# Sliding-window attention with fp32 score products and column-tiled value products, ahead of two MLPs

**Profile.** One profiled execution on the slowest core, in us unless ns is written; L12 is line 12 of the kernel. 1 busy time (PEld: TensorE's weight loads), 2 busy tenths in 40 slices (PEclk: granted clock), 3 DMA queues, 4 the chain that ended last, 5 costly groups with the idle time before them and its releaser, 6 DMA issues.

```text
span 635.0 us, 8748 instructions
## 1 busy us (share of the span) xinstructions
PE 625.8 (99%) x3225; PEld 524.5 (83%) x3225; DVE 383.6 (60%) x744; ACT 325.6 (51%) x593; POOL 176.4 (28%) x189
## 2 busy tenths in 40 slices
PE   8899999999999999999999999999999999999997
PEld 8798889888888888888888888888888888888886
DVE  4565665899997999888999855444332222322222
ACT  5776877688876777666776632222122222222211
POOL 8999961223200000000001478885200000000000
PEclk9999999999999999999999999999999999999999
DMA  7445623111110000000000133331010000010001
GB/s 205 144 142 158 183 78 86 32 51 50 52 33 1 1 1 2 0 1 0 2 0 6 47 83 100 99 99 34 1 66 1 1 0 1 3 64 0 2 0 67
DMA packets 27739, 30.08 MB, mean 47 GB/s; under 512 B 14640, under 2 KB 15152, under 8 KB 27696
## 3 DMA queue, kind: packets, MB, share of 16 engines
q1 hardware_dynamic: 27696, 29.52, 15.8%
HBM read 26.36 MB, written 3.15 MB: 46 GB/s over the span
## 4 chain that ended last, share of the span: by engine, by line
PE 95%; POOL 1%; issue 1%; DVE 1%; DMA 1%; ACT 1%; SPq 0%; POOLq 0%; DVEq 0%
PE ps L556 41%; PE ps L574 21%; PE ps L596 21%; PE ps L496 5%; PE ps L472 3%; PE ps L447 2%; PE ps L523 1%; DMA k_raw<-in_k_f_dram 1%; POOL k_lo L358 0%; POOL vs_f L384 0%; PE ps L515 0%; SPq L292 0%; ACT p_sb L658 0%; DVE x_lo L901 0%; POOL q_lo L367 0%
## 5 line engine op out<-in xcount | busy, mean ns | idle before, releaser
L556 PE MATMUL ps<-x_hi,wi_lo 128*128 128x512 f32 x384 | 150.1, 391 | 0.0
L556 PE MATMUL ps<-x_hi,wi_hi 128*128 128x512 f32 x384 | 150.0, 391 | 0.0
L556 PE MATMUL ps<-x_lo,wi_hi 128*128 128x512 f32 x384 | 149.4, 389 | 0.0
L958 DVE TENSOR_TENSOR g_lo<-pv,g_hi 128x512 fp32r<-128x512 f32 x48 | 36.3, 756 | 172.1 <-ACT g_hi L785 172.1
L785 ACT ACTIVATE g_hi<-pv 128x512 fp32r<-128x512 f32 x48 | 30.4, 633 | 198.3 <-PE ps L596 190.4
L574 PE MATMUL ps<-g_hi,wo 128*128 128x512 f32 x384 | 126.7, 391 | 0.0
L596 PE MATMUL ps<-wo,g_hi 128*128 128x512 f32 x384 | 126.0, 390 | 0.0
L556 PEld LDWEIGHTS ps<-x_lo,wi_hi 128*128 128x128 f32 x384 | 72.5, 189 | 15.3
L574 PEld LDWEIGHTS ps<-g_hi,wo 128*128 128x128 f32 x384 | 72.1, 188 | 15.6 <-issue 0.7
L596 PEld LDWEIGHTS ps<-wo,g_hi 128*128 128x128 f32 x384 | 72.1, 188 | 15.1
L556 PEld LDWEIGHTS ps<-x_hi,wi_lo 128*128 128x128 f32 x384 | 72.1, 188 | 15.0
(11 more groups left out here) (81 smaller groups left out, 879.8 us busy)
## 6 DMA issues: line engine op xcount, KB each, us to landing
raw<-in_w_in_dram SPq DMA_DIRECT2D x32, 256.0 KB, 3.1
raw<-in_w_out_dram SPq DMA_DIRECT2D x32, 256.0 KB, 2.7
v_sb<-in_v_t_dram SPq DMA_DIRECT2D x12, 256.0 KB, 3.5
out_dram<-raw SPq DMA_DIRECT2D x12, 256.0 KB, 2.3
k_raw<-in_k_f_dram SPq DMA_DIRECT2D x11, 264.0 KB, 4.7
q_raw<-in_q_f_dram SPq DMA_DIRECT2D x11, 256.0 KB, 4.8
k_raw<-in_k_f_dram SPq DMA_DIRECT2D x2, 132.0 KB, 2.3
q_raw<-in_q_f_dram SPq DMA_DIRECT2D x2, 128.0 KB, 2.2
```

What stands on the lines that cost most here:

```text
L556: last = nc.tensor.matmul(ps[:, bank, :], wt[:, f, w], xt[:, d, t], start=(k == 0), stop=(k == 3 * KT - 1))
L958: nc.vector.tensor_tensor(g_lo[:, n % 2, :], pv[:, n % 2, :], fl(g_hi[:, n % 2, :]), ALU.subtract).then_inc(glo2_done, 1)
```

**Timings so far.**

| what | value |
|---|---|
| median of 3 runs | 637.0 us (636.55 to 637.96) |
| the profiled execution's own time | 636.67 us |
| its span in the trace | 635.0 us |
| PE busy (TensorE, products) | 625.8 us, 99% |
| PEld busy (TensorE, weight loads) | 524.5 us, 83% |
| DVE busy (VectorE) | 383.6 us, 60% |
| ACT busy (ScalarE) | 325.6 us, 51% |
| POOL busy (GpSimd) | 176.4 us, 28% |

**Task.**

```python
# q, k, v: (2, 8, 768, 64) fp32; n_sink = 4, window = 128
scores = (q @ k.T) / sqrt(64)
keep = (pos_k < n_sink) | ((pos_q - pos_k >= 0) & (pos_q - pos_k < window))
scores = where(keep, scores, -1e9)
a = exp(scores - max(scores)); a = a / (sum(a) + 1e-9)
x = a @ v                               # laid out as (1536 tokens, 512)
h = x @ moe_w_in                        # 512 -> 2048
P = a0 + a1*h + a2*h**2 + a3*h**3
Q = 1 + |b0|*|h| + |b1|*h**2
x = (P / (Q + 1e-6)) @ moe_w_out        # 2048 -> 512
h = maximum(x @ moe2_w_in, 0)
out = (h * h) @ moe2_w_out              # fp32, (1536, 512)
```

**Modification.** Loaded q and k go straight to TensorE: one fp32 product per head takes the place of three fp32r products, and the splits on GpSimd (and, for the first block, on ScalarE and VectorE) are gone with their tiles. The rings hold four k blocks and three q blocks. A value product is cut in two, one for each half of the output rows (64 stationary columns each, on one half of the array's columns), and moves only the head's own 65 columns. Transposes and value products of a pair come one step (two pairs) later against its scores than before. The sink products go first into their bank and the value products accumulate on them; the copy of the transposed sink probabilities moves from ScalarE to VectorE. The transposes of x have a bank that they share with value outputs instead of one shared with the probabilities' transposes. Five output-weight tiles instead of two are split during the attention, and the products that only keep TensorE busy at the start are fewer. The diff, cut to its core:

```diff
@@ -48,10 +48,9 @@
     MASKED = -1.0e30
     Q_ONE = 1.0 + 1e-6
     PAIRS_ALL = NB * PAIRS
-    LOADS = 2
-    KB = 3
+    KB = 4
     SLOTS = PAIRS_ALL + 7
-    QB = 2
+    QB = 3
     PB = 2
     PTB = 4
     SR = HEADS * NS
@@ -78,12 +77,9 @@
         idle = sb("idle", [128, 256], f32r)
 
         att = ExitStack()
-        q_raw = sb("q_raw", [128, LOADS, PAIRS, BLK], scope=att)
-        k_raw = sb("k_raw", [128, LOADS, PAIRS, SEG], scope=att)
-        q_hi = sb("q_hi", [128, QB, PAIRS, BLK], f32r, scope=att)
-        q_lo = sb("q_lo", [128, QB, PAIRS, BLK], f32r, scope=att)
-        k_hi = sb("k_hi", [128, KB, PAIRS, SEG], f32r, scope=att)
-        v_sb = sb("v_sb", [128, KB, HEADS + 1, VD], scope=att)
+        k_sb = sb("k_sb", [128, KB, PAIRS, SEG], scope=att)
+        q_sb = sb("q_sb", [128, QB, PAIRS, BLK], scope=att)
+        v_sb = sb("v_sb", [128, KB, HEADS, VD], scope=att)
 
         vs_raw = sb("vs_raw", [3 * SR, BATCH, VD], scope=att)
...
@@ -107,7 +102,7 @@
         g_hi = sb("g_hi", [128, 2, CH], f32r)
         g_lo = sb("g_lo", [128, 2, CH], f32r)
         wo = sb("wo", [128, FT, 2, DM], f32r)
-        FREE = 2
+        FREE = 5
         AHEAD = 2
 
         def wo_hi(f):
...
+        X_BANK = 3
         O_BANK, O_RING = 2, 2
 
         H_BANK, H_RING = 4, 4
...
@@ -232,13 +225,13 @@
         FAR = [i for i in range(NB) if i % NT >= 2]
 
 
-        X_SLOTS = [PAIRS * (i + 2) for i in range(NB)]
+        X_SLOTS = [PAIRS * (i + 2) + 2 for i in range(NB)]
 
 
         t_order = []
         for s in range(0, SLOTS, 2):
-            i, g = divmod(s, PAIRS)
-            for p in (s - 2, s - 1):
+            i, g = divmod(s - 2, PAIRS)
+            for p in (s - 4, s - 3):
                 if 0 <= p < PAIRS_ALL:
                     t_order.append(("p", p))
             if g == 0 and i - 1 in FAR:
@@ -248,7 +241,7 @@
 
         T_PLACE, T_LAST = {}, {}
         for kind, k in t_order:
-            bank = {"p": k % 2, "s": 0, "x": 1}[kind]
+            bank = {"p": T_BANKS[k % 2], "s": O_BANK, "x": X_BANK}[kind]
             T_PLACE[kind, k] = bank, T_LAST.get(bank)
             T_LAST[bank] = kind, k
...
@@ -264,14 +257,12 @@
         @block.sync
         def _(sp):
             def load_qk(i):
-                if i == LOADS:
-                    sp.wait_ge(first_split, 4)
-                elif i > LOADS:
-                    sp.wait_ge(k_split, i - LOADS)
-                sp.dma_start(k_raw[:, i % LOADS], k_f[i]).then_inc(k_in[i % LOADS], 16)
-                if i > LOADS:
-                    sp.wait_ge(q_split, i - LOADS)
-                sp.dma_start(q_raw[:, i % LOADS], q_f[i]).then_inc(q_in[i % LOADS], 16)
+                if i >= KB:
+                    sp.wait_ge(scored, PAIRS * (i - KB + 2))
+                sp.dma_start(k_sb[:, i % KB], k_f[i]).then_inc(k_in[i % KB], 16)
+                if i >= QB:
+                    sp.wait_ge(scored, PAIRS * (i - QB + 1))
+                sp.dma_start(q_sb[:, i % QB], q_f[i]).then_inc(q_in[i % QB], 16)
 
             def load_v(i):
...
 
-            def split_k(i):
-                u = i % KB
-                pool.wait_ge(k_in[i % LOADS], loaded(i))
-                if i >= KB:
-                    pool.wait_ge(scored, PAIRS * (i - KB + 2))
-                nc.gpsimd.tensor_scalar(k_hi[:, u], k_raw[:, i % LOADS], 1.0, 0.0, ALU.mult, ALU.add).then_inc(k_cast, 1)
-                pool.wait_ge(k_cast, i)
-                nc.gpsimd.tensor_tensor(k_lo[:, u], k_raw[:, i % LOADS], fl(k_hi[:, u]), ALU.subtract).then_inc(k_split, 1)
-
-            def split_q(i):
-                u = i % QB
-                pool.wait_ge(q_in[i % LOADS], loaded(i))
-                if i >= QB:
-                    pool.wait_ge(scored, PAIRS * (i - QB + 1))
...
@@ -395,8 +369,6 @@
                 n = w_tile(m, f)
                 pool.wait_ge(raw_in[n % RAWS], 16 * (n // RAWS + 1))
                 if m == 1 and f == FREE:
-                    pool.wait_ge(scored, PAIRS_ALL)
-                if m == 1 and f == FREE + 1:
                     pool.wait_ge(xa_lo, NB)
                 if m == 1 and f > FREE:
...
@@ -434,18 +404,17 @@
                 blocks, slots, _ = window(i)
                 cols = BLK if len(slots) == 1 else SEG
                 if i == 0 and g % 2 == 0:
-                    pe.wait_ge(first_split, 2 + g)
+                    pe.wait_ge(first_in[g], 16)
+                    pe.wait_ge(first_in[g + 1], 16)
                 if i > 0 and g == 0:
-                    pe.wait_ge(k_split, i)
-                    pe.wait_ge(q_split, i)
+                    pe.wait_ge(k_in[i % KB], loaded(i, KB))
+                    pe.wait_ge(q_in[i % QB], loaded(i, QB))
                 if 2 * p + 1 >= S_RING:
                     pe.wait_ge(masked, 2 * p + 2 - S_RING)
-                for n, (qq, kk) in enumerate(((q_hi, k_hi), (q_lo, k_hi), (q_hi, k_lo))):
-                    for a in range(2):
-                        rows = slice(D * a, D * (a + 1))
-                        bank = s_bank(2 * p + a)
-                        last = nc.tensor.matmul(ps[:, bank, 0:len(slots) * cols].rearrange("p (j k) -> p j k", k=cols),
-                                                qq[rows, i % QB, g, :], kk[rows, blocks, g, 0:cols], start=(n == 0), stop=(n == 2))
+                for a in range(2):
+                    rows = slice(D * a, D * (a + 1))
+                    last = nc.tensor.matmul(ps[:, s_bank(2 * p + a), 0:len(slots) * cols].rearrange("p (j k) -> p j k", k=cols),
+                                            q_sb[rows, i % QB, g, :], k_sb[rows, blocks, g, 0:cols], start=True, stop=True)
                 last.then_inc(scored, 1)
 
             def t_read(kind, k):
...
@@ -486,35 +453,42 @@
                         pe.wait_ge(zeros_ready, 1)
                 if half >= O_RING and p % 2 == 0:
                     pe.wait_ge(xn_ready, half - O_RING + 1)
+                if bank == X_BANK and p % 2 == 0 and i >= 1:
+                    t_read("x", i - 1)
                 for a in range(2):
                     h = 2 * g + a
                     c = (h % 4) * VD
                     for j, slot in enumerate(slots):
                         end = i not in FAR and h % 4 == 3 and j == len(slots) - 1
 
-                        own_and_spare = flat[:, bank * CH + c:bank * CH + c + 2 * (4 * VD - c)].rearrange("p (j k) -> p j k", j=2)[:, :, 0:D + 1]
-                        last = nc.tensor.matmul(own_and_spare, pt_sb[:, p % PTB, a, j, :], v_sb[:, slot, h:h + 2, 0:D + 1],
-                                                start=(h % 4 == 0 and j == 0), stop=end, skip_group_check=True)
+                        for t in range(2):
+
+                            rows = slice(64 * t, 64 * (t + 1))
+                            last = nc.tensor.matmul(ps[rows, bank, c:c + D + 1], pt_sb[:, p % PTB, a, j, rows], v_sb[:, slot, h, 0:D + 1],
+                                                    start=(i not in FAR and h % 4 == 0 and j == 0), stop=end, skip_group_check=True)
                 last.then_inc(pv_done, 1)
 
             def turn_sinks(k):
                 pe.wait_ge(ps_ready, k + 1)
+                pe.wait_ge(xn_ready, 2 * (FAR[k] - 1) + 1)
                 bank = t_bank("s", k)
                 if k >= 1:
                     pe.wait_ge(pst_ready, k)
                 nc.tensor.transpose(ps[0:3 * SR, bank, 0:BLK], fl(p_cat[:]).rearrange("p a n -> p (a n)"),
                                     ident[:]).then_inc(ps_turned, 1)
 
-            def weigh_sinks(k):
-                pe.wait_ge(pst_ready, k + 1)
-                if k == 0:
-                    pe.wait_ge(vs_split, 1)
+            def weigh_sinks(k, u):
                 i = FAR[k]
-                for u in range(2):
-                    bank = O_BANK + (2 * i + u) % O_RING
-                    nc.tensor.matmul(ps[:, bank, 0:4 * VD], pst_sb[:],
-                                     vs_sb[:, i // NT, 4 * u:4 * u + 4, :].rearrange("p h d -> p (h d)"),
-                                     start=False, stop=True, skip_group_check=True).then_inc(o_done, 1)
+                bank = O_BANK + (2 * i + u) % O_RING
+                if u == 0:
+                    pe.wait_ge(pst_ready, k + 1)
+                    if k == 0:
+                        pe.wait_ge(vs_split, 1)
+                else:
+                    t_read("x", i - 1)
+                nc.tensor.matmul(ps[:, bank, 0:4 * VD], pst_sb[:],
+                                 vs_sb[:, i // NT, 4 * u:4 * u + 4, :].rearrange("p h d -> p (h d)"),
+                                 start=True, stop=False, skip_group_check=True).then_inc(o_done, 1)
 
             def turn_x(i):
...
@@ -563,9 +537,9 @@
                 if c == 0:
                     pe.wait_ge(w_lo, w_tile(1, f) + 1)
                 pe.wait_ge(glo_done, n + 1)
-                if n == 0:
-                    pe.wait_ge(xa_lo, NB)
                 for j in range(KT):
+                    if n == 0 and j == X_BANK:
```

(182 more changed lines are left out.)

**After the run.** New time over old: 0.987, so faster.

| kernel | median, us | ratio to the kernel before (95% interval) |
|---|---|---|
| before | 637.29 (636.55 to 637.96, 4 runs) | |
| changed | 630.09 (625.12 to 630.72, 4 runs) | 0.987 (0.9844 to 0.9895) |

The changed kernel is 1.3% faster (the interval runs from 1.1% to 1.6%). Its profiled execution took 629.69 us, with a span of 628.0 us against 635.0.

The account below looks back on a forecast made before the run. The prediction took TensorE, busy for 19.68 of 20 us, to bound the kernel where the change acts. From 637 us it took 9 us for the steps and 4 to 5 us at the start: 623.5 us, range 613 to 634.

Parts of the forecast that it names:

- TensorE sets the pace: Steady part of attention, 40 to 60 us: TensorE is busy for 19.68 of 20 us and so limits the kernel.
- a step gets shorter by the value products: Value products in each full attention step: 1.79 us would fall to an estimated 1.3 us, 0.5 us less.
- The feared case: Attention steps: neither half runs beside the other, scores take 1.8 us, value products stay at 1.8; 652 us; slower 0.08.
- Fewer moved columns or two halves: Value products: 65 moved columns on two column halves, 0.9 us a step if fully overlapped, estimated at 1.3 us.
- The scores cost 0.2 us more a step: Scores in each full step: two fp32 passes of 264 columns for four heads, about 1.1 us against 0.92.
- alone give nothing in the steady part: GpSimd, 40 to 60 us: busy for 19.17 us, but removing its q and k splits alone gives nothing there.
- The net per step: Attention: 0.3 to 0.6 us less in 20 full steps, half in four short ones, about 9 us.
- The 4 to 5 us at the start: Start: the 2.36 us split wait and 1.4 us of idle products go; about 5 us, of which 1 may return.
- the cost of the deeper pipeline: Pipeline one step deeper: it may give back 1 us of the about 5 us won at the start.

**Why the prediction was right, and where its terms were off.**

The forecast was 623.5 us (613 to 634) and faster; the kernel took 630.1. Direction and mechanism held; the sum was 6.5 us too low.

- TensorE sets the pace, and a step gets shorter by the value products: right. A full step's value products took 1.79 us before and 1.08 after, 0.7 us saved where 0.5 was forecast. This is the main cause of the result: with the value products put back on the whole array (128 stationary, 130 moved columns) and all else changed, the kernel took 641.6 us, slower than the 637.3 of before; the column halves are worth 11.5 us there. The feared case, that neither half runs beside the other, didn't come.
- Fewer moved columns or two halves: the forecast joined them. With 65 columns moved but the whole array used, 16 records took 1.82 us and the kernel 640.65 us, within the noise of the 641.58 us with 130 columns. The halves running beside each other make the gain: their records mostly start 6 to 7 ns apart, the next two 51 to 53 ns later, against 112 ns between records of the whole array. Halves with 130 moved columns were not run, so the part of the fewer columns beside the halves stays open. The Trainium skill's TensorEngine Tiling (Array Packing), Theoretical Speedup, gives up to twice the speed where a dimension is at most 64. Here the change itself cut the 128 stationary columns to two times 64, and the same work went from 1.79 to 1.08 us, 1.66 times as fast.
- The scores cost 0.2 us more a step as two passes of fp32 against three fp32r products: right, 0.92 us before, 1.10 after.
- GpSimd's splits "alone give nothing in the steady part": not tested alone, and the forecast didn't say that the column halves need their removal. With the halves alone, splits kept, the kernel took 632.5 us: GpSimd was busy for 19.16 of 20 us between 40 and 60 us, its block took 7.84 us, and TensorE's followed it. The parts support each other: halves alone gave 4.8 us, all the rest alone cost 4.3 us, and together they gave 7.2. The rest is fp32 scores, no splits, a deeper pipeline and the order of its tail in one; what each is worth wasn't measured.
- The net per step was put at 0.3 to 0.6 us: right. A block of two full steps took 8.44 us before and 7.40 after, 0.52 us a step. From block 4 to the last scores the trace gained 10.1 us in 15 steps; 1.2 us of it is idle time of TensorE that the kernel before had there (busy for 60.2 of 61.3 us) and the changed one hasn't.
- The 4 to 5 us at the start were mis-sized. The scores of block 2 came 4.81 us earlier, but a step's transposes and value products, which the deeper pipeline puts off, lay no longer ahead of them: 1.7 us, by the extra busy time behind the last scores. Another 1.1 us was gone by block 4, where TensorE waited 2.0 us for VectorE's work on xn.
- The step that failed is the cost of the deeper pipeline, put at 1 us. From the last scores to the first product with the output weights it was 20.85 us before and 26.30 after, 5.5 us more: 1.7 us are the work put off (TensorE busy for 22.6 us in place of 20.85), and 3.7 us are idle time, 3.18 of them in one wait for the first remainder of g. That remainder stands on VectorE behind the last block's x, whose transposes were put behind 12 products of the first MLP. The granted clock then fell to 0.57 on average from 110 to 114 us, the lower of its two levels, 1.2 GHz, for part of it, and the next 12 products took 4.41 us instead of 2.85. With the 5.5 us, another 1.4 us up to the end of the span was given back, 6.8 us in all where the forecast had 1. Up to the last scores the changed kernel was 13.8 us ahead, about the 13.5 that the forecast ended on. Putting those 12 products behind the transposes made the kernel 623.1 us, with waits of 0.94 and 0.42 us in place of 3.18; 2.7 us of that is read off the trace as the edit's, the rest is an earlier arrival ahead of the edit. That 623.1 us is near the forecast of 623.5 says nothing for the forecast, as it is another kernel.
- Idle time ahead of the low clock near 110 us: with TensorE kept busy there by products that nobody reads, the clock stayed at 1.00. The Trainium skill's TensorE: Matmul & The Clock Gate, HAM oscillation, has the same: a wait between groups of products lets the clock fall and the next group starts slow. By that rule, the trace agrees at the end of attention (3.18 us idle, then 0.57). Not every wait did it: the kernel before sat idle for 2.36 us ahead of the scores of block 2, and the changed one for 2.05 us ahead of 29.1 us, and the granted clock stayed at 1.00 behind both. The kernel as a whole was no faster for the filling (630.5 us): near 110 us it gave 1.0 us, and in the profiled execution the start ran late ahead of the filling and the idle products at the start took another 2.1 us.

What stays open is the spread of the changed kernel between executions, 625.0 to 631.9 us, where the kernel before has 635.6 to 638.0. Its two executions at a mean clock of 1.000 are its fastest, but the low clock explains only part: with the waits filled, three executions at 1.000 took 630.5 to 630.8 us. With the tail reordered all four took 622.9 to 623.1 us. Why the start differs from one execution to another wasn't settled.

**What to carry to other kernels.**

Where a small product is paced by its stationary side, cutting the output rows in two and giving each half of the array its own product can pay even though the number of instructions doubles (1.79 to 1.08 us a step here); cutting only the moved columns, 130 to 65, gave nothing. Before crediting such a gain, look which engine is next: here GpSimd was 96% busy, and with the halves alone a block took 7.84 us where the whole change has 7.40. A part that costs TensorE time (fp32 scores, 0.2 us a step) can then be worth having for the work it takes off GpSimd, though here it was measured only together with the rest of the change. And a pipeline made one step deeper has to be priced at its end, by the order in which the leftover work is issued, as well as at its start.

**What the runs showed of the hardware.**

- An fp32 product with 128 stationary columns leaves two records, one every 0.112 to 0.114 us, whether it moves 130 or 65 columns. With 64 stationary columns on half of the array, 32 records took 1.08 us, 0.034 us each: two mostly start 6 to 7 ns apart, the next two 51 to 53 ns later.
- The first products of an execution ran at different pace from profile to profile though the granted clock's column reads 1.00: the same eight score records of block 1's first step took 1.16 us (at 7.72 us) in the changed kernel and 2.13 us (at 9.97 us) in two kernels that differ from it only further on (the waits filled, and value products on the whole array with 65 moved columns).
- The length of a wait alone doesn't tell whether the granted clock falls behind it. Near 14 us it fell to 0.50 behind waits for k of 1.81 and 1.90 us (two profiles of the changed kernel) and didn't behind 1.26 us (value products as before) or 0.91 us (the reordered tail); but it stayed at 1.00 behind 2.36 us in the kernel before and behind 2.05 us ahead of 29.1 us in the changed one.
